# Attention scores of the second tile in pairs of chunks, with 64-column score tiles, halved k loads, a new first-tile order and an early mish table

### What is the reference?

```python
scores = scale * np.matmul(q, k.transpose(0, 1, 3, 2))
thresh = np.max(scores, axis=-1, keepdims=True) - tau
scores = np.where(scores >= thresh, scores, -1000000000.0)
attn = np.exp(scores - np.max(scores, axis=-1, keepdims=True))
attn = attn / (np.sum(attn, axis=-1, keepdims=True) + 1e-09)
x = np.matmul(attn, v)                      # then to (2304, 512)
h = x @ w_in                                # 512 -> 2048
x = (h * np.tanh(np.log1p(np.exp(h)))) @ w_out          # mish, h above 20 kept
g = x @ w_gate                              # 512 -> 1536
out = (g * (1.0 / (1.0 + np.exp(-g))) * (x @ w_val)) @ w_out2
```

### What was edited?

The scores of the first two tiles are computed in tiles of 64 rows by 64 columns, one matmul for each 64 queries and each key half, where before a matmul took up to 128 queries. For this k is stored a second and a third time in DRAM with the left 288 keys in the upper 64 rows and the right 288 in the lower ones, and the loads of these tiles fetch 288 columns where they fetched 576. In the second tile the planner lets an even chunk start only when the bank pair of the odd chunk behind it is free too, and prefers a step of the same matmul shape as the one before, so that two chunks come together. The planner's durations for scores and values change, and the strings of the first tile's order are new. A one-column activation (`warm`) loads the mish table at the end of the tile before; the last output block is copied and stored in two halves, the right one through ScalarE's queue.

```diff
+SHAPE = 0.1
 FIRST_TILE = {
     "PE": ({"s": "scores", "t": "tpose", "v": "values"},
-           "sssssstttsstttsstvtvtstsvvtvststtttsvsvvtttstsvttvtstsvvvtvtttvttttvvvvv"),
+           "sssssstttsstttssvvtttssvtttvsstttvstsvtttvvssvvtttstsvvvtttvttvttttvvvvv"),
...
+def tiled(k):
+    return k[0] == "values" or k[0] == "scores" and 2 * CHUNK[k[1]][0] < WHOLE_HEADS
...
-                add("ACT", 0.2 + 0.00096 * n, 5, ("q_scaled", H), (("load_qk", H), 2.6))
+                add("ACT", 0.2 + 0.00096 * n, 5, ("q_scaled", H), (("load_qk", H), 3.6 if H == 0 else 2.6))
...
-                    pace = unit_end(UNITS * (tile - 1) + int(PACE * UNITS * (C - first) / (last - first)))
-                ends = []
-                for H in heads_in(C):
+                    at = (C - first) // 2 * 2 if whole else C - first
+                    pace = unit_end(UNITS * (tile - 1) + int(PACE * UNITS * at / (last - first)))
+                two = whole and not alone and C % 2 == 0
+                ends = [(("mask", C - 1), near)] if two else []
+                for H in heads_in(C) + (heads_in(C + 1) if two else []):
                     ends += [(("q_scaled", H), near), (("q_low", H), near), (("k_low", H), near)]
-                time = (0.6 if alone else 0.7) if whole else 0.53 * len(heads_in(C))
+                time = 0.56 if whole else 0.53 * len(heads_in(C))
...
-                    add("PE", 1.1 * (n / 600 + 0.02), 0, ("values", J, key), (("load_v", 2 * J + 1), 3.0),
+                    add("PE", n / 600 + 0.02, 0, ("values", J, key), (("load_v", 2 * J + 1), 3.0),
...
-            add("PE", 0.2 + KC * (n / 600 + 0.05), 0, ("values", J, 0), (("load_v", 2 * J + 1), 3.0),
+            add("PE", KC * (n / 600 + 0.05), 0, ("values", J, 0), (("load_v", 2 * J + 1), 3.0),
...
+        add("ACT", 0.22, 0, ("warm", m), (("x_high", 0, DC - 1) if m == 0 else unit_end(UNITS * m - 1), 0.0), table="mish")
...
-            t, _, _, e, k = min((s for s in open_steps if s[3] == soon[3] and s[0] <= soon[0] + PATIENCE[soon[3]]), key=lambda s: s[1:3])
+            t, _, _, e, k = min((s for s in open_steps if s[3] == soon[3] and s[0] <= soon[0] + PATIENCE[soon[3]]),
+                                key=lambda s: (s[3] == "PE" and tiled(s[4]) < in_tiles, s[1], s[2]))
...
             if e == "PE":
-                free[e] += SWITCH * ((k[0] == "tpose") != (last_pe == "tpose"))
-                last_pe = k[0]
+                free[e] += SWITCH * ((k[0] == "tpose") != (last_pe == "tpose")) + SHAPE * (tiled(k) != in_tiles)
+                last_pe, in_tiles = k[0], tiled(k)
...
-        k_f, _ = sb("k_f", [P, SLOTS, SEQ], F32, over=spot)
+        k_f, _ = sb("k_f", [P, SLOTS, HALF], F32, over=spot)
...
+        def k_halves(head, H):
+            return kt[head, :, K_HALVES[keys_of(H).start > 0]]
...
-                    sp.dma_start(k_f[:, slot, :], kt[head, :, keys_of(H)]).then_inc(k_f_loaded[slot], 16)
+                    sp.dma_start(k_f[:, slot, :], k_halves(head, H)).then_inc(k_f_loaded[slot], 16)
...
-                sp.dma_start(k_raw[:, slot, :], kt[head, :, keys_of(H)]).then_inc(k_loaded[slot], 16)
+                if H < WHOLE_HEADS:
+                    sp.dma_start(k_raw[:, slot, 0:HALF], k_halves(head, H)).then_inc(k_loaded[slot], 16)
+                else:
+                    sp.dma_start(k_raw[:, slot, :], kt[head, :, keys_of(H)]).then_inc(k_loaded[slot], 16)
...
                         rows = slice(half * DH, (half + 1) * DH)
-                        for H in heads_in(C):
-                            q, k = qk_of(H)
-                            left = n * (H % 2)
-                            q0, q1 = max(b * P, left), min((b + 1) * P, left + n)
-                            last = nc.tensor.matmul(s_banks(C)[q0 - b * P:q1 - b * P, half, :], q[rows, q0 - left:q1 - left],
-                                                    k[rows, half * HALF:(half + 1) * HALF], start=True, stop=True)
+                        for to in (slice(0, DH), slice(DH, P)):
+                            odd, at = divmod(b * P + to.start, n)
+                            q, k = qk_of(2 * J + odd)
+                            last = nc.tensor.matmul(s_banks(C)[to, half, :], q[rows, at:at + DH],
+                                                    k[rows], start=True, stop=True)
...
+            def warm():
+                act.activation(warmed, q_scale, ACT.Mish)
...
+            def keep_right():
+                m, d = len(TILES) - 1, DC - 1
+                right = slice(left_of(m, d), TILES[m])
+                act.wait_ge(right_ready, 1)
+                cols = slice(sum(TILES[:m]) + right.start, sum(TILES))
+                act.dma_start(out_t[d, :, cols], o_sb[:, d % 2, right]).then_inc(right_stored, 16)
...
-                dve.tensor_copy(o_sb[:, d % 2, 0:TILES[m]], m_bank(m, N_O + d)).then_inc(out_ready, 1)
+                width = left_of(m, d)
+                dve.tensor_copy(o_sb[:, d % 2, 0:width], m_bank(m, N_O + d)[:, 0:width]).then_inc(out_ready, 1)
+                if width < TILES[m]:
+                    dve.tensor_copy(o_sb[:, d % 2, width:TILES[m]], m_bank(m, N_O + d)[:, width:]).then_inc(right_ready, 1)
```

More of the change, by code:

```diff
@@ L140, in keys_of @@
     return slice(SEQ - DH, 2 * SEQ - DH) if joined(H // 2) and H % 2 else slice(0, SEQ)
+K_HALVES = slice(2 * SEQ - DH, 2 * SEQ - DH + HALF), slice(2 * SEQ - DH + HALF, 3 * SEQ - DH)
 def heads_in(C):
@@ L268 @@
     "PE": ({"s": "scores", "t": "tpose", "v": "values"},
-           "sssssstttsstttsstvtvtstsvvtvststtttsvsvvtttstsvttvtstsvvvtvtttvttttvvvvv"),
+           "sssssstttsstttssvvtttssvtttvsstttvstsvtttvvssvvtttstsvvvtttvttvttttvvvvv"),
     "ACT": ({"q": "q_scaled", "e": "exp", "c": "p_copy", "h": "x_high", "w": "w_high"},
-           "qqeewwqeewqweeqccceeccqceeccqceechccececcqceecccceechcceeccccchcccwwcwh"),
+           "qqeewwweeqqweecccweecccqeecqcceeqccceechccceeqccceechccceeccccchcccwcwh"),
     "DVE": ({"r": "rowmax", "m": "mask", "i": "recip", "l": "x_low"},
-           "rrmmirirmmirirmmririmmirirmmrirmimirlrmimriirmmirirmmilrirmmiill"),
+           "rrmmirrimmirrmmiririmmirirmmirrimmirrimmilrrimmirrimmilrirmmiill"),
     "POOL": ({"t": "thresh", "e": "eps", "n": "norm", "w": "w_low"},
-           "tteettnenenttweentntenentntwewtetnewntetnenetntneenttneentnteennwww"),
+           "ttewetntnentetwenetntenentntewetntnewtetnenenttneenttnewentnteennww"),
     "SP": ({"q": "load_qk", "v": "load_v", "w": "load"},
-           "qqqqwwwvvvwqqqvwvqwvwvv"),
+           "qqqqwvvwwwqwqvvqwqvwvvv"),
 }
@@ L474, in order @@
         turn = dict.fromkeys(names, 0)
-        table, mished = "exp", 0
-        out, last_pe = [], None
+        table, mished, in_mish = "exp", 0, False
+        out, last_pe, in_tiles = [], None, False
         fixed = {e: [kinds[letter] for letter in letters] for e, (kinds, letters) in FIRST_TILE.items()}
@@ L484, in order @@
                     kind = self.step[k][5]
-                    if kind == "exp" and mished % FC1:
+                    if kind == "exp" and in_mish:
                         continue
@@ L498, in order @@
             mished += k[0] == "mish"
+            in_mish = k[0] == "warm" or in_mish and not (k[0] == "mish" and mished % FC1 == 0)
             free[e] = t + self.step[k][1]
             if e == "PE":
-                free[e] += SWITCH * ((k[0] == "tpose") != (last_pe == "tpose"))
-                last_pe = k[0]
+                free[e] += SWITCH * ((k[0] == "tpose") != (last_pe == "tpose")) + SHAPE * (tiled(k) != in_tiles)
+                last_pe, in_tiles = k[0], tiled(k)
             out.append((t, len(out), k))
@@ L534, in build @@
         ntau, _ = sb("ntau", [P, 1])
+        warmed, _ = sb("warmed", [P, 1])
         nmax, _ = sb("nmax", [P, P_SLOTS])
@@ L556, in build @@
         g_raw, _ = sb("g_raw", [P, FC1, BANK], F32, over=spot)
-        k_f, _ = sb("k_f", [P, SLOTS, SEQ], F32, over=spot)
-        q_f, _ = sb("q_f", [P, SLOTS, TILES[0]], F32, over=spot + 4 * SLOTS * SEQ)
+        k_f, _ = sb("k_f", [P, SLOTS, HALF], F32, over=spot)
+        q_f, _ = sb("q_f", [P, SLOTS, TILES[0]], F32, over=spot + 4 * SLOTS * HALF)
         w_raw, _ = sb("w_raw", [P, W_RAW, UW * P])
@@ L602, in qk_of @@
         def qk_of(H):
-            return (q_f[:, H % SLOTS], k_f[:, H % SLOTS]) if H < ALONE_HEADS else (q_raw[:, H % 2], k_raw[:, H % 2])
+            return (q_f[:, H % SLOTS], k_f[:, H % SLOTS]) if H < ALONE_HEADS else (q_raw[:, H % 2], k_raw[:, H % 2, 0:HALF])
         ident_step = sem("ident_step")
@@ L637, in build @@
         stored = [sem(f"stored{i}") for i in range(2)]
+        right_ready, right_stored = sem("right_ready"), sem("right_stored")
         def low_done(r):
@@ L650, in build, with left_of @@
         block = ctx.enter_context(nc.Block())
+        def left_of(m, d):
+            return TILES[m] // 2 if (m, d) == (len(TILES) - 1, DC - 1) else TILES[m]
+        def k_halves(head, H):
+            return kt[head, :, K_HALVES[keys_of(H).start > 0]]
```

(14 more changed lines are left out.)

### What does the profiler show before the change?

How to read it: one execution, slowest core, us unless ns; L and a number is a source line. 1 busy time by engine, 2 the same in 40 slices (tenths; PEclk the granted TensorE clock), 3 DMA queues, 4 the chain that set the end, 5 groups by cost and what they waited for, 6 DMA issues and landing times.

```text
span 1127.3 us, 16940 instructions
## 1 busy us (share of the span) xinstructions
PE 1108.6 (98%) x6008; PEld 912.8 (81%) x6008; DVE 472.4 (42%) x939; ACT 459.3 (41%) x814; POOL 501.6 (44%) x688
## 2 busy tenths in 40 slices
PE   6999999999999999999999999999999999999998
PEld 3598888889888899887787778887787878888887
DVE  6636766521765762007554650036455510001210
ACT  6776555445544551344433440454343312401210
POOL 5677566645644663345334560454343322400220
PEclk9999999999999999999999999999999999999999
DMA  5487677888666788654454587554443456555552
GB/s 181 159 295 267 212 249 253 272 286 272 217 215 205 249 281 275 204 197 168 139 178 153 163 276 228 196 195 155 143 168 130 165 161 217 188 196 196 189 199 98
DMA packets 94626, 230.76 MB, mean 205 GB/s; under 512 B 16208, under 2 KB 31568, under 8 KB 94544
## 3 DMA queue, kind: packets, MB, share of 16 engines
q1 hardware_dynamic: 94400, 229.68, 61.6%
q10 hardware_dynamic: 144, 0.00, 0.0%
HBM read 189.27 MB, written 40.37 MB: 204 GB/s over the span
## 4 chain that ended last, share of the span: by engine, by line
PE 94%; DMA 3%; SPq 1%; DVE 1%; issue 1%; POOL 1%; ACT 1%; ACTq 0%; DVEq 0%
PE ps_m L729 24%; PE ps_m L731 24%; PE ps_m L730 24%; PE ps_x L802 6%; PE ps_x L828 5%; PE ps_s L757 3%; PE ps_s L771 2%; PE ps_s L772 2%; DMA w_raw<-weights 1%; PE ps_m L828 1%; DMA q_raw<-qt 1%; PE ps_x L824 1%; POOL p_t L1132 0%; PE ps_m L802 0%; DMA k_f<-kt 0%
## 5 line engine op out<-in xcount | busy, mean ns | idle before, releaser
L729 PE MATMUL ps_m<-x_hi,w_sp 128*128 128x512 f32 (+2 forms) x800 | 300.9, 376 | 2.8 <-ACT g_raw L949 1.7
L731 PE MATMUL ps_m<-x_hi,w_sp 128*128 128x512 f32 (+2 forms) x800 | 295.4, 369 | 0.0
L730 PE MATMUL ps_m<-x_lo,w_sp 128*128 128x512 f32 (+2 forms) x800 | 295.1, 369 | 0.0
L729 PE MATMUL ps_m<-g_hi,w_sp 128*128 128x512 f32 (+2 forms) x560 | 211.9, 378 | 0.1
L731 PE MATMUL ps_m<-g_hi,w_sp 128*128 128x512 f32 (+2 forms) x560 | 206.9, 369 | 0.0
L730 PE MATMUL ps_m<-g_lo,w_sp 128*128 128x512 f32 (+2 forms) x560 | 206.7, 369 | 0.0
L729 PEld LDWEIGHTS ps_m<-x_hi,w_sp 128*128 128x128 f32 x800 | 150.2, 188 | 32.0 <-issue 10.5
L1026 DVE SCALAR_TENSOR_TENSOR p_t<-ps_s,thr,p_t 128x576 f32<-128x576 f32 x144 | 116.4, 815 | 138.8 <-ACT p_t L926 127.4
L731 PEld LDWEIGHTS ps_m<-x_hi,w_sp 128*128 128x128 f32 x800 | 150.2, 188 | 22.2
L730 PEld LDWEIGHTS ps_m<-x_lo,w_sp 128*128 128x128 f32 x800 | 150.3, 188 | 19.5
L1019 DVE TENSOR_REDUCE nmax<-ps_s 128x1 f32<-128x576 f32 x144 | 107.3, 752 | 86.2 <-PE ps_s L772 72.3
(11 more groups left out here) (62 smaller groups left out, 1196.1 us busy)
## 6 DMA issues: line engine op xcount, KB each, us to landing
w_sp<-scratch SPq DMA_DIRECT2D x238, 512.0 KB, 3.3
scratch<-w_sp SPq DMA_DIRECT2D x68, 512.0 KB, 3.9
w_raw<-weights SPq DMA_DIRECT2D x102, 256.0 KB, 4.2
k_raw<-kt SPq DMA_DIRECT2D x56, 288.0 KB, 3.8
v_f<-v SPq DMA_DIRECT2D x64, 128.0 KB, 2.4
out_t<-o_sb SPq DMA_DIRECT2D x12, 256.0 KB, 4.0
k_f<-kt SPq DMA_DIRECT2D x8, 288.0 KB, 4.0
q_raw<-qt SPq DMA_DIRECT2D x8, 256.0 KB, 4.5
```

Of the source, the lines that this page charges most:

```text
L729: nc.tensor.matmul(ps, w_h, x_h, start=first, stop=False)
L730: nc.tensor.matmul(ps, w_h, x_l, start=False, stop=False)
L731: return nc.tensor.matmul(ps, w_l, x_h, start=False, stop=last)
```

### What were the times without the change?

| | before |
|---|---|
| median of 3 runs | 1128.69 us (1128.66 to 1129.42) |
| profiled execution, its own time | 1129.18 us |
| span of the profile | 1127.3 us |
| granted TensorE clock | 1.00 |
| TensorE busy, whole span | 1108.6 us (98%) |
| TensorE busy, 0 to 52 us | 42.07 us, DMA engines busy 0.53 |
| TensorE busy, 57 to 204 us | 146.82 us of 147, DMA engines busy 0.79 |
| TensorE busy, 211 to 236 us | 23.50 us of 25, DMA engines busy 0.83 |
| TensorE busy, 236 to 1122 us | 883.34 us of 886 |
| start of the first matmul | 5.58 us |
| last output: copy on VectorE, store | from 1124.14 us for 0.69 us; issued at 1124.86 us |

### Faster or slower?

The edit saved 1.0% of the run time.

The changed kernel takes 1117.12 us (1116.84 to 1118.77, 4 runs) where the one before took 1128.7 us: a ratio of 0.9899, 95% interval 0.9882 to 0.9916, 11.6 us less. The profiled execution took 1117.05 us, with a span of 1115.2 us against 1127.3 us.

A forecast was written before the change was run, and what follows sets the result against it. TensorE, busy for nearly the whole span, was taken to set the time. Gains of 2.7 + 1.0 + 0.3 + 1.5 + 0.3 + 0.8 + 0.3 = 6.9 us, less about 0.7 us, gave 1122.5 us, between 1117.5 and 1127.

The forecast's parts named there:

- what a second chunk costs: Second tile's scores on TensorE: a lone chunk was taken to cost about 0.68 us of its own.
- its saved edges: Second tile's scores: 0.09 us ahead and 0.10 us behind, paid 14 times instead of 28, gain 14 x 0.19 = 2.7 us.
- more if neighbouring chunks pack better: Second tile's smaller score tiles: a possible gain beyond the 1.0 us counted for 24 chunks, given no size.
- the give-back: Waits for weights in the denser schedule: about 0.7 us taken off the summed gain.
- The prediction's way to the other side: Chunk pairs wait for the second mask, softmax results and weights come late: some 8 us of new waits, near 1130 us.
- The small form: Second tile's scores in smaller tiles: 0.04 us less for each of 24 chunks, gain 1.0 us.
- The early mish table: Second tile's first mish: the table load leaves TensorE's one wait of 1.7 us, gain 1.5 us.
- The first tile: First tile: 0.8 us for the new order, 0.3 us for a shorter first k wait, 0.6 us on 16 chunks, much hidden.
- the earlier k: Start of the kernel: halved k loads may shorten TensorE's wait of 5.6 us for the first k by 0.3 us.
- The new order of steps: First tile, where TensorE is idle for a fifth of the time: gain 0.8 us.
- The tail: End of the kernel: the last output in halves, copied and stored on two queues, gain 0.3 us.

### Why was the prediction right in direction and too small?

The forecast was 1122.5 us, between 1117.5 and 1127; measured were 1117.12 us, just below the range. The gain was 11.6 us where 6.2 had been summed. Between the two traces the spans differ by 12.1 us; of the 5.9 us that the sum lacks, 3.5 lie in the first feed-forward, 1.6 in the second and 1.4 in the first tile, and 0.6 of them were lost again in the third feed-forward.

**Main cause.** The scores of the second tile now come in pairs of chunks, which saves 3.8 us on TensorE (worked out below), and its waits in that stretch fell from 1.5 to 0.2 us. With the pairing alone undone the changed kernel takes 1121.6 us, 4.5 us more, and its first feed-forward is 4.2 us longer. This is the largest single part, though the planner's new durations and its preference for the same shape come close: with them alone undone that stretch is 4.0 us longer. And pairs pay only in a schedule that keeps TensorE fed. With the small scores and the pairs alone in the old kernel the time was 1128.4 us, no gain against the 1128.7 of the old kernel. TensorE then waited 2.7, 1.5 and 1.4 us, the longest time for a copy that stood on ScalarE behind a weight that landed late, and its clock fell to half twice. Undone alone, the planner's part costs 3.8 us, the halved k loads 2.2 us, the small form 3.0 us, the early table 2.5 us (medians). In the first feed-forward, pairs, planner, form and k loads undone one by one cost 4.2 + 4.0 + 3.0 + 2.3 = 13.5 us, where the whole change gained 6.5: each part is worth more beside the others.

**The step that failed first: what a second chunk costs.** The prediction took a chunk as 0.68 us wherever it stands and gave the pair only its saved edges, 14 x 0.19 = 2.7 us. Two chunks side by side take 1.17 us in the wide form and 1.13 us in the small one: the second adds 0.49 us. So a pair saves 0.19 us of packing on top of 0.19 us of edges. The old kernel already had some chunks side by side (24 runs for 28 chunks, 14 after), so ten pairs are new: 10 x 0.38 = 3.8 us. A pair's packing could have been read from the old trace, which has a wide pair of 1.17 us at 92.85 us. The clause "more if neighbouring chunks pack better" named it without a price. That the number of pairs, 14 for 10, was too high hid part of the error: the term is short by 1.1 us.

**The step that failed most: the give-back had the wrong sign.** The prediction took off 0.7 us for weights that come late. In the trace the first feed-forward has next to no wait left between its first product and its end (0.2 us), and one of 1.5 us that the old kernel had is gone: the waits gave 1.3 us where 0.7 had been taken off, an error of 2.0 us. The stretch shrank by 6.5 us, against the 3.0 us that edges, form and give-back had come to: 3.8 us for new pairs, about 0.6 for the form, 1.3 for the waits, and the rest, some 0.8 us, at transposes and products, not taken apart. The prediction's way to the other side, 8 us of new waits with late weights, was a real mechanism in the old schedule: there small scores and pairs alone brought 6.1 us of waits in this stretch against 1.5.

**The small form.** Priced at 0.04 us for each of 24 chunks, 1.0 us. Between two chunks of one shape it is 0.04 us for each run of chunks, about 0.6 us. But put back alone to the wide form, the same stretch is 3.0 us longer: four of the 14 pairs then join a wide chunk and a small one and take 1.33 us and not 1.13, which with the other ten makes 1.2 us, and 1.1 us are new waits; 0.6 us stay unexplained.

**The early mish table.** Priced at 1.5 us. Removed alone it made the second feed-forward 2.6 us longer: a wait of 1.3 us for the first mish is back, the other waits grew by 0.2 us, and about 0.7 us come from products 0.207 us apart in the longest row of them, where they stand 0.203 us apart with the early table. The second feed-forward shrank by 3.1 us in all, and about 1.0 us of it is this distance (0.2035 us against 0.2050 on average, over some 740 products); what sets it is open. With the old planner costs this stretch still gained 2.4 us of the 3.1, with the old first-tile order 2.0.

**The first tile.** Priced at 1.4 us with the earlier k, measured at 2.8. The halved loads moved the first matmul 0.65 us forward (0.3 was forecast). Up to 1.4 us of the 2.8, by estimate, come from the moment at which TensorE reached its full pace, 16.6 us after and 19.4 us before, and no run shows that the edit moves it. Two kernels with the same first tile, the old one with small scores and the one with pairs as well, reached it at 17.8 and 21.7 us and ended this stretch 1.3 and 0.4 us earlier than the old kernel. So of the small form's worth here no more can be said than that it lies within this scatter. The new order of steps was given 0.8 us; with the old order put back the kernel took 1117.4 us against 1117.1, which is within the scatter of this stretch among kernels with the same order.

**The tail.** Priced at 0.3 us, measured as 0.2 by the end of the span. The third feed-forward gave back 0.6 us, with a longer wait for a normalised row (1.47 us against 0.69), which nobody had priced.

In the Trainium skill, "TensorEngine Tiling (Array Packing)", section "Tiling Modes", a change of the tiling mode drains TensorE. The trace agrees in part: a run of scores among the 128 x 128 products costs 0.09 us ahead and 0.10 us behind. But a run of transposes, of the products' own shape, costs nothing ahead and still 0.08 us behind, so a change of mode is not the only thing that costs an edge.

### What carries over to other kernels?

Price an operation from the trace both alone and next to its own kind: the second of a pair can be much cheaper than the first, and the change of array shape is paid once for each run. Mixed shapes side by side lose part of this: 1.33 us a pair against 1.17 and 1.13 for pairs of one shape. A gain on the busiest engine arrives only if the steps that feed it move forward as well; where several engines run in-order lists laid down by a planner, give the planner durations near the measured ones, and regroup with them: with the old ones the changed kernel was 3.8 us slower. When parts of a change interact, undoing each alone adds up to more than the change, and adding one or two alone may show nothing. And before a gain at the start of a kernel is credited to an edit, look at when TensorE reached its full pace.

### What did the runs show of the hardware?

After an idle time of 2.73 us TensorE's granted clock fell from 1.00 to 0.50 of full speed, from 2.4 to 1.2 GHz, for 3.4 us, from 212.9 to 216.3 us; it began 0.4 us after work had resumed (kernel before with small scores and pairs; columns: stretch, its length, busy time and instructions of TensorE, its weight loads, VectorE, ScalarE and GpSimd, granted clock, DMA share, GB/s):

```profile
211.00:212.00 1.00, 0.00 (x0) 0.00 (x0) 0.00 (x0) 0.76 (x2) 0.00 (x0) 1.00 1.07 436
212.00:213.00 1.00, 0.51 (x6) 0.54 (x8) 0.00 (x0) 1.00 (x3) 0.32 (x1) 0.94 0.97 389
213.00:214.00 1.00, 1.00 (x10) 0.92 (x8) 0.85 (x1) 0.12 (x1) 1.00 (x2) 0.50 0.91 344
...
216.00:217.00 1.00, 1.00 (x7) 1.00 (x7) 0.47 (x1) 0.00 (x0) 1.00 (x2) 0.85 0.98 385
```

The 20 matmuls that ran in it took 3.06 us to the next product where they otherwise take 1.78 us, a loss of 1.3 us. In the same execution the clock fell once more, for 3.4 us behind an idle time of 2.77 us at 243.35 us; products stood 0.37 us apart in it where they otherwise stand 0.21 us, about 1.6 us lost over ten of them. With the old planner costs the same place had an idle time of 2.35 us, and the granted clock stayed at 1.00. A wait can thus cost more than its own length.

TensorE reached its full pace, read from transposes 0.109 us apart and not 0.213, only 16.5 to 21.7 us after the start of the span, by the kernel and the execution. The windows of the profile show 1.00 there, because the first record of the granted clock comes only with the rise. The two kernels with the same first tile that reached it at 17.8 and 21.7 us, with waits equal within 0.1 us before that, ended the stretch 0.83 us apart.

Products of 448 columns stand either 0.203 or 0.207 us apart through a whole unbroken row: 120 of them after each other took 24.11 us in the changed kernel and 24.59 us in the one before, at a granted clock of 1.00 in both.

A table load took 1.28 us, and ScalarE's next function began 0.01 us behind it. The Trainium skill, "ScalarE: Activation LUTs", section "What ACT_TABLE_LOAD costs", has the same 1283 ns for the load but adds about 1380 ns of drain; no row here shows that drain, and the measurement decides: a switch cost 1.3 us.
